# Logits computed with the padded gates as the standing operand, and three changes to the order of work in the expert slots

## What was changed

The operands of the gate product change places: `gates_sb`, padded to 32 columns per 128 rows of the model dimension, stands, and the turned rows `x2T` move. The four partial products go to four groups of 32 partitions of the bank; ScalarE copies them for all four tiles, and a second product (`joined`) with the constant `join` adds them up and turns the sum back to tokens. Picking and counting come one step later, scaling rows one step later. In slot 1 VectorE's relu comes ahead of the next list column. ScalarE's `hs_hi` of slot s+1 comes ahead of `ysb` of slot s. GpSimd stores the last slot behind its loop.

```diff
 def logits(j):
   def step(g, banks):
     pe.wait_ge(x2t_sb, g * GT + (j + 1))
+    if j == 0 and g > 1:
+        pe.wait_ge(placed, g - 1)
+    if j == 0 and g == NG:
+        pe.wait_ge(guess_ready, 1)
     for c in range(DC):
-        ins = mm(RB[:, j * 2 * NE:(j + 1) * 2 * NE], x2T[:, j % 2, c * P:(c + 1) * P], gates_sb[:, c, :],
-                 c == 0, c == DC - 1)
-    ins.then_inc(lg_done, 1)
+        ins = mm(RB[c * GM:(c + 1) * GM, j * P:(j + 1) * P], gates_sb[:, c, :], x2T[:, j % 2, c * P:(c + 1) * P],
+                 True, True)
+    ins.then_inc(lt_psum, 1)
+def joined(g, banks):
+    pe.wait_ge(lt_sb, g)
+    for j in range(GT):
+        ins = mm(RB[:, j * 2 * NE:(j + 1) * 2 * NE], lgT[:, j * P:(j + 1) * P], join, True, True)
+    ins.then_inc(lg_done, GT)
 ROUTE_PE = {1: [turn_row(0)], 2: [turn_row(1), logits(0)], 3: [turn_row(2), logits(1)],
-            4: [turn_row(3), logits(2)], 5: [logits(3)], 9: [ranks]}
+            4: [turn_row(3), logits(2)], 5: [logits(3)], 6: [joined], 9: [ranks]}
...
             turn_h()          # of slot 0
+            joined(NG, XL)
...
+def copy_logits(g, banks):    # ScalarE
+    act.wait_ge(lt_psum, g * GT)
+    act.activation(lgT[:, :], RB[:, 0:GT * P], ACT.Copy).then_inc(lt_sb, 1)
-ROUTE_ACT = {2: copy_row(0), 3: copy_row(1), 4: copy_row(2), 5: copy_row(3), 7: exp_logits, 8: exp_gate}
+ROUTE_ACT = {2: [copy_row(0)], 3: [copy_row(1)], 4: [copy_row(2)],
+             5: [copy_row(3)], 6: [copy_logits], 8: [exp_logits], 9: [exp_gate]}
-ROUTE_DVE = {6: pick_expert, 7: count_picks, 9: scale_rows, 10: find_places}
+ROUTE_DVE = {7: [pick_expert], 8: [count_picks], 10: [scale_rows, find_places]}
...
             copy_row(3)(NG, XL)
+            copy_logits(NG, XL)
             split_weights(0, 16, W2_CHUNKS[1:2])
... ScalarE, in each slot (in the written-out slots and in the loop alike)
-for hf in range(2):
-    act.wait_ge(et_psum, 2 * s + hf + 1)
-    high(hs_hi[:, hf * 512:(hf + 1) * 512], ET[hf][:, :], hs_high)
 ...
 split_next(then, W1_CHUNKS)
+split_h(s + 1)               # the three lines above, for the next slot
 act.wait_ge(yout[u], s0 * (16 // RING) + DMA_START)
 act.wait_ge(slot_done, s + 1 + START)
 act.activation(ysb[:, u, :], EY[u % 2][:, :], ACT.Copy, scale=xg[:, u, DM:DM + 1]).then_inc(y_sb, 1)
... VectorE, in each slot
+dve.wait_ge(slot_done, s + START)
 for hf in range(2):
     dve.wait_ge(hs_high, 2 * s + hf + 1)
     low(hs_lo[:, at], ET[hf][:, :], hs_hi[:, at], hs_ready)
 if s == 1:
     make_table()
     dve.wait_ge(table_ready, 1)
     dve.wait_ge(idx_in, 32)
+if s == 1:
+    relu(s + 1)
 if s >= 1:
     dve.wait_ge(xs_psum, s + START)
     dve.wait_ge(oi_ready, s + 2)
     dve.tensor_copy(gidx[:, (s + 3) % RING:(s + 3) % RING + 1], column(s + 3)).then_inc(gi_ready, 1)
 ...
-relu(s + 1)
+if s != 1:
+    relu(s + 1)
... GpSimd
 n = pool.value_load(table[0:1, TN:TN + 1], min_val=EARLY + 1, max_val=SLOTS)
+last = pool.snap((n - 1) % RING)
+last_ready = pool.snap(n + 2)
 with pool.Fori(EARLY, SLOTS + 1, RING) as s0:
+  with pool.If(s0 + 2 <= n):
     for u in range(RING):
         s = s0 + u
-        with pool.If(s + 1 <= n):
+        with pool.If(s + 2 <= n):
...
 for u in range(RING):
-    pool.wait_ge(yout[u], (n + (RING - 1 - u)) // RING * 16 + DMA_START)
+    with pool.If(last == u):
+        pool.wait_ge(oi_ready, last_ready)
+        pool.wait_ge(y_sb, last_ready)
+        pool.sem_inc(last_rows, 1)
+        pool.indirect_dma_start(out, IndexOn(ap=oidx[:, u:u + 1], axis=0), ysb[:, u, :], None,
+                                bounds_check=last_token, oob_is_err=False).then_inc(y_last, 16)
+for u in range(RING):
+    pool.wait_ge(yout[u], (n + (2 * RING - 2 - u)) // RING * 16)
+pool.wait_ge(y_last, 16)
```

More of the change, by code:

```diff
@@ L81, in build_kernel @@
     assert GROUP_DONE == [10, 20, 24]
+    GM = P // DC
     RING = 4
@@ L114, in sem @@
             return ctx.enter_context(nc.semaphore(name))
-        cst = sb("cst", [P, P + NB + VOFF], F32)
-        ident, vavg = cst[:, 0:P], cst[:, P:]
+        cst = sb("cst", [P, P + NB + VOFF + 2 * NE], F32)
+        ident, vavg, join = cst[:, 0:P], cst[:, P:P + NB + VOFF], cst[:, P + NB + VOFF:]
         ones_bf = sb("ones_bf", [P, P], BF16)
         before_bf = sb("before_bf", [P, P], BF16)
-        gates_sb = sb("gates_sb", [P, DC, 2 * NE], F32)
+        gates_sb = sb("gates_sb", [P, DC, GM], F32)
         logit = sb("logit", [P, GT, 2 * NE], F32)
@@ L235, in build_kernel @@
         x2T = row_mem("x2T", [P, 2, DM], F32)
+        lgT = row_mem("lgT", [P, GT * P], F32)
         xrow_last = region(WOUT_HI, WOUT_LO)("xrow_last", [P, GT, ROW], F32)
@@ L289, in build_kernel @@
             gates_in xs_split x_low0 x_ready l1_done h_neg h_exp g_full g_high g_ready l2_done row_act
-            row_dve x2t_psum x2t_sb lg_done rt rt_exp rt_e pick_ready rank_psum placed x2_out scattered
+            row_dve x2t_psum x2t_sb lg_done rt rt_exp rt_e pick_ready rank_psum placed x2_out scattered y_last last_rows
             tb guess_step guess_ready table_ready idx_in gi_first gi_ready oi_ready wsplit_hi wsplit_lo xs_psum xs_high
-            xs_ready eh_done relu_act relu_dve et_psum hs_high hs_ready y_sb slot_done scale_ready cum_init warm_zero q_copied""".split()
+            xs_ready eh_done relu_act relu_dve et_psum hs_high hs_ready y_sb slot_done scale_ready cum_init lt_psum lt_sb warm_zero q_copied""".split()
         (consts, cst_in, bf_in, k_copied, kq_ready, q_zero, ksum_done, ksum_ready, vm_done, vm_sb,
@@ L295, in build_kernel @@
          gates_in, xs_split, x_low0, x_ready, l1_done, h_neg, h_exp, g_full, g_high, g_ready, l2_done, row_act,
-         row_dve, x2t_psum, x2t_sb, lg_done, rt, rt_exp, rt_e, pick_ready, rank_psum, placed, x2_out, scattered,
+         row_dve, x2t_psum, x2t_sb, lg_done, rt, rt_exp, rt_e, pick_ready, rank_psum, placed, x2_out, scattered, y_last, last_rows,
          tb, guess_step, guess_ready, table_ready, idx_in, gi_first, gi_ready, oi_ready, wsplit_hi, wsplit_lo,
          xs_psum, xs_high, xs_ready, eh_done, relu_act, relu_dve, et_psum, hs_high, hs_ready, y_sb, slot_done,
-         scale_ready, cum_init, warm_zero, q_copied) = (sem(n) for n in names)
+         scale_ready, cum_init, lt_psum, lt_sb, warm_zero, q_copied) = (sem(n) for n in names)
         k_in = [[sem(f"k_in{b}{p}") for p in range(PAIRS)] for b in range(B)]
@@ L1032, in step @@
                     if j >= 2:
-                        act.wait_ge(lg_done, g * GT + (j - 1))
+                        act.wait_ge(lt_psum, (g - 1) * GT + (j - 1))
                     act.activation(x2T[:, j % 2, :], banks[j % len(banks)][:, :], ACT.Copy).then_inc(x2t_sb, 1)
                 return step
+            def copy_logits(g, banks):
+                act.wait_ge(lt_psum, g * GT)
+                act.activation(lgT[:, :], RB[:, 0:GT * P], ACT.Copy).then_inc(lt_sb, 1)
             def exp_logits(g, banks):
@@ L1070, in split_tile, with split_h @@
                 high(xs_hi[:, u % 2, :], EX[:, :], xs_high)
+            def split_h(s):
+                for hf in range(2):
+                    act.wait_ge(et_psum, 2 * s + hf + 1)
+                    high(hs_hi[:, hf * 512:(hf + 1) * 512], ET[hf][:, :], hs_high)
             def relu(s):
@@ L1096, in _ @@
                 if g > 0 and f in ROUTE_ACT:
-                    ROUTE_ACT[f](g, XB)
+                    for step in ROUTE_ACT[f]:
+                        step(g, XB)
                 if F >= LAST - 2:
@@ L1115, in _ @@
                     now, then = next_experts(s)
-                for hf in range(2):
-                    act.wait_ge(et_psum, 2 * s + hf + 1)
-                    high(hs_hi[:, hf * 512:(hf + 1) * 512], ET[hf][:, :], hs_high)
+                if s == 0:
+                    split_h(0)
                 if s == 0:
@@ L1150, in _ @@
                         split_next(then, W1_CHUNKS)
+                        with act.If(s + 1 < n):
+                            split_h(s + 1)
                         act.wait_ge(yout[u], s0 * (16 // RING) + DMA_START)
@@ L1428, in _ @@
                 if g > 0 and f in ROUTE_DVE:
-                    ROUTE_DVE[f](g)
+                    for step in ROUTE_DVE[f]:
+                        step(g)
                 if g == NG - 1 and f == 11:
@@ L1578, in layouts @@
     wout = w_out.reshape(FF // P, P, DM)
-    gates = np.concatenate([w_gate, w_ogate], axis=1).reshape(DM // P, P, 16).transpose(1, 0, 2)
+    gates = np.zeros((P, DM // P, 32), np.float32)
+    gates[:, :, 0:16] = np.concatenate([w_gate, w_ogate], axis=1).reshape(DM // P, P, 16).transpose(1, 0, 2)
     consts, consts_bf = constants()
@@ L1601, in constants @@
     masks = np.ascontiguousarray(np.concatenate([sel, mask.reshape(P, 4 * 120)], axis=1)[0:80])
-    return np.concatenate([ident, vavg], axis=1), (masks.view(np.uint32) >> np.uint32(16)).astype(np.uint16)
+    join = np.zeros((P, 16), np.float32)
+    for part in range(4):
+        join[part * 32 + np.arange(16), np.arange(16)] = 1.0
```

(1 more changed line is left out.)

## The computation

```python
# q, k, v: 2 x 8 heads x 768 x 64; local and block attention gives x of 1536 tokens x 512
x = elu(x @ w_in) @ w_out                       # 512 -> 2048 -> 512
logits = x @ w_gate                             # 8 experts
e_idx = np.argmax(logits, axis=1)
gate_w = softmax(logits)[np.arange(N), e_idx]
eom = 1.0 / (1.0 + np.exp(-(x @ w_output_gate)))
for e in range(8):
    mask = e_idx == e
    h = np.maximum(x[mask] @ w1[e], 0.0)        # 512 -> 1024
    out[mask] = gate_w[mask, None] * eom[mask, e, None] * (h @ w2[e])   # 1024 -> 512
```

## Where the time went without the edit

| | |
|---|---|
| median of 3 runs | 567.33 us |
| profiled execution, its own time | 565.85 us |
| span of that execution | 564.1 us |
| TensorE clock granted, mean | 0.993 of full |
| PE busy | 541.3 us (96%) |
| DVE busy | 259.7 us (46%) |
| ACT busy | 258.3 us (46%) |
| POOL busy | 95.6 us (17%) |
| chain that ended last, by engine | PE 83%, ACT 5%, issue 3%, DMA 3%, DVE 3% |

### One profiled run, no edit

The page is one execution under the profiler, slowest core; times in us unless marked ns, Lnnn a source line. Parts: engine busy times, 40 slices in busy tenths (PEclk is TensorE's granted clock), DMA queues, the critical chain, the costliest instruction groups (busy, mean ns, idle before and its releaser), DMA issues.

```text
span 564.1 us, 10177 instructions
## 1 busy us (share of the span) xinstructions
PE 541.3 (96%) x3325; PEld 447.0 (79%) x3326; DVE 259.7 (46%) x576; ACT 258.3 (46%) x564; POOL 95.6 (17%) x191
## 2 busy tenths in 40 slices
PE   8799999999999999999999999999999999999994
PEld 7688887888888888888888887887878888887773
DVE  4767665446432224422312444668486222238611
ACT  2777965646544333434333333642475222247421
POOL 2647950000000000120000022003211211111001
PEclk9989999999999999999999999999999999999998
DMA  8794223232200000300000036421999111118100
GB/s 252 234 266 122 87 81 99 88 112 77 76 0 1 0 1 1 77 0 1 0 1 0 1 77 226 149 51 47 331 335 347 38 58 37 48 45 298 43 0 24
DMA packets 23833, 52.64 MB, mean 93 GB/s; under 512 B 3695, under 2 KB 3903, under 8 KB 23792
## 3 DMA queue, kind: packets, MB, share of 16 engines
q1 hardware_dynamic: 20720, 44.96, 25.5%
q0 software_dynamic: 3072, 7.15, 3.7%
HBM read 44.76 MB, written 7.14 MB: 92 GB/s over the span
## 4 chain that ended last, share of the span: by engine, by line
PE 83%; ACT 5%; issue 3%; DMA 3%; DVE 3%; SPq 1%; DVEq 1%; ACTq 0%; POOL 0%; POOLq 0%
PE bank L626 78%; ACT bank L959 2%; PE bank L841 2%; PE bank L808 1%; DMA xg<-x_rows,gidx 1%; PE bank L661 1%; DMA qd<-in_q 1%; DVE wexp L1175 1%; ACT wexp L952 1%; PE bank L749 1%; DMA vW<-in_v 1%; DVE maxr L1188 1%; SPq L345 1%; ACT vW L970 0%; DVE xT L1214 0%
## 5 line engine op out<-in xcount | busy, mean ns | idle before, releaser
L626 PE MATMUL bank<-x_hl,win_hi 128*128 128x512 f32 x384 | 119.2, 391 | 0.0
L1239 DVE SCALAR_TENSOR_TENSOR hexp<-hexp,bank 128x512 f32<-128x512 f32 x48 | 33.0, 688 | 143.6 <-ACT hexp L1008 143.6
L1006 ACT ACTIVATE hexp<-bank 128x512 f32<-128x512 f32 x48 | 28.8, 600 | 127.8 <-PE bank L626 127.8
L626 PEld LDWEIGHTS bank<-x_hl,win_hi 128*128 128x128 f32 x384 | 72.0, 188 | 16.6
L626 PE MATMUL bank<-wout_hi,g_hi 128*128 128x512 f32 x192 | 77.1, 402 | 0.8 <-DVE xT L1214 0.8
L626 PE MATMUL bank<-wexp,xs_hi 128*128 (+1 forms) x240 | 74.7, 392 | 1.4 <-DVE wexp L1175 1.4
L626 PE MATMUL bank<-wout_lo,g_hi 128*128 128x512 f32 x192 | 75.9, 395 | 0.0
L626 PE MATMUL bank<-wout_hi,g_lo 128*128 128x512 f32 x192 | 75.4, 395 | 0.0
L626 PE MATMUL bank<-x_hl,win_lo 128*128 128x512 f32 x192 | 75.3, 392 | 0.0
L626 PE MATMUL bank<-wexp,hs_hi 128*128 (+1 forms) x240 | 59.6, 400 | 1.7 <-ACT hs_hi L952 1.7
L563 POOL DMA_INDIRECT token_of_place<-tok_id,place x12 | 12.6, 1052 | 283.1 <-issue 162.0
(11 more groups left out here) (183 smaller groups left out, 764.6 us busy)
## 6 DMA issues: line engine op xcount, KB each, us to landing
estage<-in_w SPq DMA_DIRECT2D x40, 512.0 KB, 5.7
vW<-in_v SPq DMA_DIRECT2D x24, 192.0 KB, 4.7
stage<-in_w_in SPq DMA_DIRECT2D x16, 256.0 KB, 2.8
stage<-in_w_out SPq DMA_DIRECT2D x16, 256.0 KB, 2.6
kT<-in_k SPq DMA_DIRECT2D x8, 400.0 KB, 5.8
qd<-in_q SPq DMA_DIRECT2D x8, 384.0 KB, 6.3
x_rows<-xrow SPq DMA_DIRECT2D x2, 1026.0 KB
x_rows<-xrow_last SPq DMA_DIRECT2D x1, 1026.0 KB
```

The source lines that it names most:

```text
L626: return pe.matmul(o, l, r, start=start, stop=stop, skip_group_check=True)
L1006: act.activation(hexp[:, F % 2, :], HB[F % 2][:, :], ACT.Relu, scale=-1.0).then_inc(h_neg, 1)
L1239: dve.scalar_tensor_tensor(out=hexp[:, F % 2, :], in0=hexp[:, F % 2, :], scalar=-1.0, in1=HB[F % 2][:, :], op0=ALU.add, op1=ALU.max).then_ ...
```

## Measured

Run time went down by 1.1%.

The kernel takes 561.18 us, the median of 6 runs (560.02 to 563.47), against 567.6 us of the kernel before (6 runs): ratio 0.9888, 95% interval 0.9866 to 0.9909. The profiled execution took 563.47 us, the longest of the six, with a span of 561.7 us.

The account below looks back on a forecast made before the run. The prediction took TensorE, busy 96% of the span, to bound the kernel. Savings of 2.5 (gate products), 1.67 (last slot's wait) and 0.8 us (last store) made 5.0 us, giving 562.4 us, range 559.6 to 565.8.

Parts of the forecast that it names:

- gate products: Routing in the second and third group: eight tiles with 128 moving columns, less two `joined` products, save about 2.5 us.
- the earlier high parts: ScalarE's `hs_hi` ahead of `ysb` removes TensorE's wait in the last slot, 1.67 us; other slots already cover theirs.
- the last store: End of the kernel: with no loop for GpSimd to leave behind its last store, an estimated 0.8 us less.
- The last group: Gate products of the last token group: zero gain, since its chain goes through ScalarE's copies and `joined` adds there.
- The earlier relu of VectorE: Relu ahead of the list column removes 1.14 us of idle before the transposes, returning as a longer gather wait: zero.
- The rival: Partition groups do not overlap; three `joined` cost 2.85 us, copy and gather 2 more: 569.7 us; slower given 0.05.

## Afterwards

### Why the prediction was right in its sum, and where its terms were off

The forecast was 562.4 us, 5.0 us less, from three terms: 2.5 for cheaper gate products, 1.67 for the earlier high parts, 0.8 for the last store. Measured is 561.18 us, ratio 0.9888 (0.9866 to 0.9909), 6.4 us less. The main cause is the one with the smallest term: GpSimd no longer drains and walks out of its loop behind the last store, which alone gave 3.9 us (3.1 by the trace). That the sum came near is partly luck: that term was 2.3 us too small by the trace, and the gate products' some 2.1 us too large.

- **The last store, forecast 0.8 us: mis-sized by a factor of four.** I took the landing of the rows for what ends the kernel, and the loop behind it for a trifle. In the kernel before the bytes had moved by 560.2 us and the span ended at 564.1. With this part alone the stretch from the last store's start to the end fell from 6.22 to 3.09 us and the kernel took 563.91 us against 567.78 on the same chip (ratio 0.9955, 0.9923 to 0.9987). Skipping only the conditions of the two empty rounds shortened the stretch to 4.98 us (566.25 us): 1.24 us for six conditions. The other 1.89 us are the rest of the way out of the loop, and what of the store's `drain` outlasts the transfer; how they divide was not measured. Now the end follows the last bytes by 0.8 us.
- **ScalarE's high parts of the next slot ahead of its result copy, forecast 1.67 us for the last slot and nothing elsewhere: mechanism right, the "nothing elsewhere" wrong.** Alone it took 564.92 us against 567.78 (ratio 0.9953, 0.9934 to 0.9971). The last slot's wait went, 1.83 us of TensorE's time, and ScalarE, free earlier, also cut a wait for split weights from 0.80 to 0.27 us. From slot 3 to the last slot's layer 2 2.25 us were gained.
- **Gate products, forecast 2.5 us net: mis-sized, some 0.4 us.** The forecast had the passes to four groups of partitions overlap, 0.3 to 0.5 us for the eight of 128 rows, and that was right: they take 0.42 us. Added up in one group they take 1.06 us, and that kernel 568.24 us; the adding up in one place was not tested by itself. The Trainium skill, TensorEngine Tiling (Array Packing), Key Properties, says that different tiles, by which it means independent parts of the array, can run weight loads and products in parallel; 0.42 against 1.06 us agree with it. Wrong was what the insertion costs around them. From the transposes' start to the next dense product 128 rows went from 1.25 to 0.88 us: 0.37 saved, not 0.45 to 0.65, partly because the gate product now starts 0.10 us later behind the transposes. The same section of that page says that changing the tiling mode drains TensorE; a gap fits that, though no run here isolates it. Counted one dense product further, since that one too comes a little later, the saving is 0.34 to 0.36 us; four of them give 1.38 us, the joining products of the group cost 0.90 counted in the same way, and the second group of 512 tokens gained 0.49 us, not 1.25.
- **The last group, forecast as zero.** In the kernel with the gate products alone, what was saved before slot 0's turn of hidden rows (1.20 us) was spent behind it (1.54 us): 0.81 on the joining product, most of the rest on waiting for low parts of weights from VectorE (0.36 us in one wait). About zero was right. That kernel took 567.40 us (ratio 0.9992, 0.9972 to 1.0012).
- **The earlier relu of VectorE, forecast as zero because TensorE's 1.14 us of idle time would come back as a wait for gathered rows: borne out by one trace of three.** With the relu early, slot 1's turn of hidden rows to slot 2's took 12.67, 12.66 and 12.67 us (13.69 before). In the next slot 0.32 us came back in the kernel after (12.73 against 12.41), 0.91 with scaling put back early (13.32), and 0.02 in the kernel with one group of partitions (12.43). It was never run alone, so its share of the median is open; the traces put it between 0.1 and 1.0 us.
- **The rival, that the four groups of partitions do not overlap and the kernel ends at 569.7 us,** did not come true. The kernel that sends all partial products to one group shows its price: 568.24 us, even with the other gains in it.

The part-by-part medians add up (3.9 + 2.9 + 0.4 = 7.2 us against 6.4 measured) within their intervals. A small part of the difference is visible: ScalarE's change brings the last result nearer to the store before it, and GpSimd, walking out of its loop between the two stores, then starts the last one 0.15 us later behind the result than in the kernel before. A missed give-back turned up in the profiled execution of the kernel after: 1.8 us of waiting for the first gathered rows. Scaling in step 9 again fetched the list 1.4 us sooner relative to the places and brought that wait to 0.2 us, yet the time stayed at 561.51 us (four runs), and with late scaling and the gate products alone the wait was 0.4 us. How it varies from one execution to the next stays open.

The 2.64 us by which the two profiled executions differ before the first dense product go with the granted clock: its mean up to there was 0.98 of full in the trace of before and 0.94 in that of after. Over all eight traces that stretch took 76.22 to 78.11 us at a mean of 0.98, 76.92 to 77.61 at 0.96, and 78.86 and 78.87 at 0.94. The change also enlarges the constants that are loaded there (87 to 95 KB, and the gates from 32 to 64 KB); no run separates what that costs.

### What to carry to other kernels

Look at what the engine that issues the last transfer still executes after it, and compare the end of the span with the time when the last bytes moved: what it executes after those bytes is paid in full, while the same instructions ahead of the wait for the last result cost 0.15 us here. Price a product inserted into a dense stream from the start of the instruction before it to the start of the one behind it, not from its busy time. When one engine serves two consumers, put the part that the bounding engine needs first in front.

### What the runs showed of the hardware

A fall of the granted clock can pass for an effect of the change. In the kernel that only skips empty rounds of GpSimd's loop, TensorE's stretch from slot 0's to slot 1's turned hidden rows was 12.31 us instead of 10.67. Windows of its trace (us, then busy time of each engine, granted clock, DMA share, GB/s):

```profile
365.00:371.00 6.00, 6.00 (x47) 5.52 (x46) 1.92 (x2) 3.39 (x6) 0.00 (x0) 1.00 0.00 0
371.00:374.00 3.00, 3.00 (x18) 2.90 (x18) 2.15 (x7) 1.71 (x3) 0.00 (x0) 0.64 0.03 5
374.00:377.00 3.00, 3.00 (x12) 2.37 (x12) 2.76 (x13) 2.24 (x5) 0.00 (x0) 0.79 0.00 0
377.00:380.00 3.00, 3.00 (x18) 2.35 (x17) 1.65 (x5) 0.74 (x2) 0.00 (x0) 1.00 0.48 182
```

TensorE was busy throughout in the 6 us before, at the full clock of 2.4 GHz; then the granted mean was 0.64 and 0.79 for 3 us each, so part of the time at 1.2 GHz. The kernel with the last store moved alone shows the same fall and the same 12.31 us; the kernel before does not, in its profiled execution, at the same place of the program. Neither edit reaches TensorE there.
